# Masking the scores of a chunked recurrence with predicated copies alone

**Trace summary.** How to read it: one execution, slowest core, us unless ns; L and a number is a source line. 1 busy time by engine, 2 the same in 40 slices (tenths; PEclk the granted TensorE clock), 3 DMA queues, 4 the chain that set the end, 5 groups by cost and what they waited for, 6 DMA issues and landing times.

```text
span 885.3 us, 19370 instructions
## 1 busy us (share of the span) xinstructions
PE 844.1 (95%) x8368; PEld 707.2 (80%) x8368; DVE 502.5 (57%) x647; ACT 339.2 (38%) x662; POOL 113.8 (13%) x89
## 2 busy tenths in 40 slices
PE   3777999999999999999999999999999999999998
PEld 2444688777787777777888999999999999999997
DVE  5788686887887887884254633433433333333332
ACT  1452443624534524524344433333323323333332
POOL 3101133133133133131000000000000000000000
PEclk9988999999999999999999999999999999999999
DMA  9752240440441341300302001000000000000000
GB/s 342 274 142 64 52 115 26 91 112 29 91 109 33 91 101 40 91 26 20 161 0 107 1 1 36 1 1 36 1 1 31 6 1 23 14 0 13 22 0 36
DMA packets 12766, 51.81 MB, mean 59 GB/s; under 512 B 1792, under 2 KB 4864, under 8 KB 10960
## 3 DMA queue, kind: packets, MB, share of 16 engines
q1 hardware_dynamic: 12336, 48.63, 19.0%
q10 hardware_dynamic: 288, 1.84, 0.5%
q0 software_dynamic: 64, 0.20, 0.1%
HBM read 45.94 MB, written 4.72 MB: 57 GB/s over the span
## 4 chain that ended last, share of the span: by engine, by line
PE 78%; DVE 12%; issue 5%; ACT 2%; POOL 1%; DMA 1%; DVEq 0%; POOLq 0%; ACTq 0%
PE bank L869 23%; PE bank L669 18%; PE HB L889 11%; PE bank L682 6%; PE bank L889 6%; PE PT L889 6%; DVE X L482 5%; PE bank L756 2%; PE HB L302 2%; PE HB L321 2%; POOL abl L720 1%; PE HB L310 1%; DVE T L486 1%; PE PT L355 1%; DVE XR L565 1%
## 5 line engine op out<-in xcount | busy, mean ns | idle before, releaser
L1066 DVE SCALAR_TENSOR_TENSOR graw<-gt,bank 128x512 f32<-128x512 f32 x95 | 65.3, 688 | 179.9 <-ACT gt L973 179.9
L973 ACT ACTIVATE gt<-bank 128x512 f32<-128x512 f32 x95 | 56.9, 599 | 188.2 <-PE bank L869 188.2
L669 PE MATMUL bank<-xh,w12l 128*128 128x512 f32 x288 | 115.4, 401 | 0.0
L669 PE MATMUL bank<-xh,w12h 128*128 128x512 f32 x288 | 114.1, 396 | 0.0
L869 PE MATMUL bank<-zh,wil 128*128 128x512 f32 x288 | 114.0, 396 | 0.0
L869 PE MATMUL bank<-zl,wih 128*128 128x512 f32 x288 | 113.7, 395 | 0.0
L669 PE MATMUL bank<-xl,w12h 128*128 128x512 f32 x288 | 113.2, 393 | 0.0
L869 PE MATMUL bank<-zh,wih 128*128 128x512 f32 x288 | 111.9, 389 | 0.0
L1068 DVE TENSOR_TENSOR gl<-graw,gh 128x512 fp32r<-128x512 f32 x95 | 65.8, 693 | 66.3 <-ACT gh L977 66.3
L977 ACT ACTIVATE gh<-graw 128x512 fp32r<-128x512 f32 x95 | 60.0, 632 | 72.0 <-DVE graw L1066 72.0
L482 DVE TENSOR_TENSOR X<-X,T 128x1024 f32<-128x1024 f32 x60 | 83.1, 1385 | 2.5
(11 more groups left out here) (121 smaller groups left out, 1576.5 us busy)
## 6 DMA issues: line engine op xcount, KB each, us to landing
nrk<-in_rk SPq DMA_DIRECT2D x11, 768.0 KB, 6.9
X<-in_rkT SPq DMA_DIRECT2D x20, 384.0 KB, 7.1
nv<-in_vp SPq DMA_DIRECT2D x12, 512.0 KB, 4.1
out_y<-osb SPq DMA_DIRECT2D x24, 192.0 KB, 1.9
W<-in_wT SPq DMA_DIRECT2D x22, 192.0 KB, 3.6
w<-in_w3T SPq DMA_DIRECT2D x8, 512.0 KB, 8.3
w12raw<-in_w SPq DMA_DIRECT2D x3, 1024.0 KB, 8.8
wiraw<-in_w_in SPq DMA_DIRECT2D x1, 3072.0 KB, 10.0
```

The lines of the kernel that those rows point to most:

```text
L669: last = nc.tensor.matmul((pa if kind == "a" else pb)[:, :], lhs, (xh, xl, xh)[part][par][:, kk, :], start=(i == 0), stop=(i == UP // 2 - 1))
L973: nc.scalar.activation(gt[:], hb[f % 2][:, :], ACT.Relu, bias=3.0).then_inc(act_t, 1)
L1066: nc.vector.scalar_tensor_tensor(graw[:], gt[:], 6.0, hb[f % 2][:, :], ALU.min, ALU.mult).then_inc(dve_g, 1)
```

**Starting point.**

| What | Value |
|---|---|
| time, median of 3 | 886.88 us (886.46 to 887.46) |
| the profiled execution | 887.41 us, span 885.3 us |
| TensorE (PE) busy | 844.1 us, 95% of the span |
| VectorE (DVE) busy | 502.5 us, 57% |
| ScalarE (ACT) busy | 339.2 us, 38% |
| GpSimd (POOL) busy | 113.8 us, 13% |
| 30 to 64 us | PE 23.34, DVE 27.52, ACT 16.73 us busy of 34 |
| 64 to 98 us | PE 28.13, DVE 27.18, ACT 15.00 us busy of 34, granted clock 0.84 |
| 200 to 234 us | PE 33.30, DVE 27.77, ACT 14.99 us busy of 34, granted clock 1.00 |
| 234 to 268 us | PE 33.79, DVE 29.00, ACT 16.67 us busy of 34, granted clock 1.00 |
| 460 to 885 us | PE 421.90, DVE 158.65, ACT 145.71 us busy of 425 |

**Computes.**

```python
for t in range(S):
    cur = np.einsum('bhd,bhe->bhde', u[None] * kt, vt)
    y[:, :, t] = np.einsum('bhd,bhde->bhe', rt, state + cur)
    state = wt[:, :, :, None] * state + np.einsum('bhd,bhe->bhde', kt, vt)
x = y.transpose(0, 2, 1, 3).reshape(B * S, H * D)
x = ((x @ w1) * (x @ w2) @ w3) @ w_out
h = x @ w_in
out = (h * np.clip(h + 3.0, 0.0, 6.0) / 6.0) @ w_out2
```

**Patch.** The copy of all the first scores into AS on ScalarE is gone; VectorE now takes them by a predicated copy under a new mask (same block, not above the diagonal), placed at the head of its slot 1. The diagonal tile Dg, which ScalarE filled by 16 scaled copies of an identity pattern, is gone; the predicated copy of the diagonal reads the coefficients themselves, spread along the row. AS is set to zero once at the start. kGT no longer shares room with Dg and doesn't wait for it. GpSimd builds three masks instead of two, and the identity pattern `diag` no more.

```diff
-            pe.wait_ge(act_A, n + 1)
+            pe.wait_ge(dve_p, 2 * n + 1)
             pe_blocks(pe)
         elif slot == 3:
             pe.wait_ge(dve_up, n + 1)
-            pe.wait_ge(dve_p, n + 1)
+            pe.wait_ge(dve_p, 2 * n + 2)
             pe_keys(pe, n)
...
-    def diagonals(act, n, o):
-        if n == 0:
-            act.wait_ge(setup_pool, 1)
-        act.wait_ge(dve_coef, n + 1)
-        if n:
-            act.wait_ge(pe_S, n)
-        for j in range(o * Q, (o + 1) * Q):
-            last = nc.scalar.activation(Dg[:, j, :], diag[:], ACT.Copy, scale=coef[:, j:j + 1])
-        last.then_inc(act_dg, 1)
...
-        if slot == 0:
-            act.wait_ge(pe_L, 2 * n + 1)
-            if n:
-                act.wait_ge(pe_Y, n)
-            nc.scalar.activation(AS[:], HB[:].rearrange("s o (q t) -> s (o q) t", t=HALF), ACT.Copy).then_inc(act_A, 1)
-        elif slot == 1:
+        if slot == 1:
             copies(act, n, 2)
-            diagonals(act, n, 0)
         elif slot == 2:
-            diagonals(act, n, 1)
             if n + 1 < ROUNDS:
                 square(act, n + 1)
         elif slot == 3:
-            act.wait_ge(dve_dg, n + 1)
...
-        def take_blocks():
+        def take(level):
             e.wait_ge(setup_pool, 2)
-            e.wait_ge(pe_L, 2 * n + 2)
-            e.wait_ge(act_A, n + 1)
+            e.wait_ge(setup_dve, 1)
+            e.wait_ge(pe_L, 2 * n + level + 1)
+            if level == 0:
+                e.wait_ge(pe_Y, n)
             nc.vector.copy_predicated(
-                AS[:], mask[:, 0, :].unsqueeze(1).to_broadcast([P, 2 * Q, HALF]),
+                AS[:], mask[:, level, :].unsqueeze(1).to_broadcast([P, 2 * Q, HALF]),
                 HB[:].rearrange("s o (q t) -> s (o q) t", t=HALF)).then_inc(dve_p, 1)
 
         def take_diagonal():
-            e.wait_ge(act_dg, 2 * (n + 1))
-            e.wait_ge(dve_p, n + 1)
+            e.wait_ge(dve_coef, n + 1)
+            e.wait_ge(dve_p, 2 * n + 2)
             nc.vector.copy_predicated(
-                AS[:], mask[:, 1, :].unsqueeze(1).to_broadcast([P, 2 * Q, HALF]), Dg[:]).then_inc(dve_dg, 1)
+                AS[:], mask[:, 2, :].unsqueeze(1).to_broadcast([P, 2 * Q, HALF]), spread(coef[:], HALF)).then_inc(dve_dg, 1)
...
         elif slot == 1:
+            take(0)
             e.wait_ge(dve_u, 2 * n + 2)
-            e.wait_ge(pe_L, 2 * n + 1)
             ln.wait()
             nc.vector.tensor_tensor(outer(XR, 32), outer(X[n % 2], 32), over(rec32, 32), ALU.mult).then_inc(dve_R, 1)
...
         elif slot == 2:
-            take_blocks()
+            take(1)
...
+        nc.vector.memset(AS[:], 0.0).then_inc(setup_dve, 1)
         dve_round(dve, ln, 0, 0, -1, 0)
```

More of the change, by code:

```diff
@@ L151, in program @@
     SQ = room("SQ", [P, NQ], FP32)
-    mtmp = room("mtmp", [P, 2, 2, HALF], FP32, sq_at)
+    mtmp = room("mtmp", [P, 3, 2, HALF], FP32, sq_at)
     W = room("W", [P, NQ], FP32)
@@ L160, in program @@
     AS = room("AS", [P, 2 * Q, HALF], FP32)
-    Dg = room("Dg", [P, 2 * Q, HALF], FP32)
-    kGT = room("kGT", [P, Q, P], FP32, cursor[0] - 2 * Q * HALF * 4)
+    kGT = room("kGT", [P, Q, P], FP32)
     state = room("state", [P, NG, Q, 2 * HD], FP32)
@@ L165, in program @@
     dec = room("dec", [P, Q, 2 * HD], FP32)
-    diag = room("diag", [P, HALF], FP32)
     nrk = room("nrk", [P, 2, 2, GB, PAIRS * D], FP32)
@@ L171, in program @@
     coef = room("coef", [P, 2 * Q], FP32)
-    mask = room("mask", [P, 2, HALF], U8)
+    mask = room("mask", [P, 3, HALF], U8)
     assert cursor[0] <= nc.sbuf_usable_end, cursor[0]
@@ L221, in program @@
     wi_in, wo2_in = sem("wi_in"), [sem(f"wo2_in{q}") for q in range(4)]
-    setup_pool, dve_pad = sem("setup_pool"), sem("dve_pad")
+    setup_pool, setup_dve, dve_pad = sem("setup_pool"), sem("setup_dve"), sem("dve_pad")
     pe_L, pe_K, pe_turn, pe_Y, pe_S = (sem("pe_" + x) for x in ("L", "K", "turn", "Y", "S"))
@@ L227, in program @@
     pe_h, pe_g, pe_o = sem("pe_h"), sem("pe_g"), sem("pe_o")
-    act_sq, act_R, act_A, act_dg, act_K, act_x = (
-        sem("act_" + x) for x in ("sq", "R", "A", "dg", "K", "x"))
+    act_sq, act_R, act_K, act_x = (
+        sem("act_" + x) for x in ("sq", "R", "K", "x"))
     act_warm = sem("act_warm")
@@ L575, in bonus @@
             if m:
-                e.wait_ge(act_dg, 2 * m)
+                e.wait_ge(dve_dg, m)
             nc.vector.tensor_reduce(coef[:], nrk[:, 0].rearrange("t o b (p d) -> t (o b p) d", d=D),
@@ L1116, in _ @@
         lp.wait()
[L1117 to L1120, removed]
+        nc.gpsimd.affine_select(out=ident[:], in_=ident[:], compare_op=ALU.not_equal, fill=1.0, base=0,
+                                pattern=[[-1, P]], channel_multiplier=1).then_inc(setup_pool, 1)
         lp.inc(nc.gpsimd.memset(mtmp[:], 1.0))
[L1122 to L1127, removed]
+        inside, before, same = mtmp[:, 0], mtmp[:, 1], mtmp[:, 2]
+        for tile_, pattern, mult, op in (
+                (inside, [[HALF, 2], [1, HALF]], -1, ALU.is_gt),
+                (inside, [[-HALF, 2], [-8, 8], [0, 8]], 1, ALU.is_ge),
+                (before, [[HALF, 2], [8, 8], [0, 8]], -1, ALU.is_gt),
+                (before, [[-HALF, 2], [0, HALF]], 1, ALU.is_ge),
+                (same, [[HALF, 2], [1, HALF]], -1, ALU.is_ge),
+                (same, [[-HALF, 2], [-1, HALF]], 1, ALU.is_ge)):
             lp.wait()
-            lp.inc(nc.gpsimd.affine_select(out=tile_, in_=tile_, compare_op=op, fill=0.0, base=base,
+            lp.inc(nc.gpsimd.affine_select(out=tile_, in_=tile_, compare_op=op, fill=0.0, base=0,
                                            pattern=pattern, channel_multiplier=mult))
```

**After the run.** New time over old: 1.0040, so close to no change.

The changed kernel takes 889.97 us (median of 6 runs, 888.84 to 890.47) against 886.67 us before (885.42 to 887.46). The ratio is 1.0040, with a 95% interval of 1.0028 to 1.0052: 3.3 us slower. The profiled execution has a span of 888.0 us (885.3 before).

The account below looks back on a forecast made before the run. TensorE was taken as the limit from about 100 to 404 us; about 0.4 us on each of ten full rounds, 4 us, and nothing on the first two gave 890.5 us, range 885.0 to 896.0.

Parts of the forecast that it names:

- The main cause: VectorE, full rounds: an added predicated copy of about 1.32 us stands in front of the rescaling that TensorE waits for.
- the outcome that it set against its own: First two rounds shorten through the vanished diagonal wait and freed ScalarE, later slack absorbs the copy: near 884.5 us; faster 0.22.
- How much of the copy reaches TensorE: Before the second scores: all of 1.32 us without slack, about 0.5 us with 0.76 us slack; about 0.4 us per full round.
- still more slack: Some rounds before the second scores have slack beyond 0.76 us, read from VectorE's wait of 10.6 us over 8 rounds.
- The vanished wait for the diagonal tile: VectorE, after the second scores: 12.5 us of waiting over 10 rounds goes, mostly shortening nothing that TensorE waits for.
- Nothing in the first two rounds: First two rounds: the added copy and the vanished diagonal wait cancel, so no change in time.

**Why the prediction was right in its time and half right in its terms.**

The forecast was 890.5 us (885.0 to 896.0), slower; the kernel took 889.97 us. The main cause is the one it named. The predicated copy of the first scores (used inside a block) that was added to VectorE stands in front of the rescaling whose result TensorE waits for before the second scores (used between blocks). VectorE begins the copy at 264.39 us in one round and the rescaling 1.22 us later; in that round the second scores start 8.80 us after the first instead of 7.72. With only that copy given back to ScalarE, the kernel took 881.99 us instead of 889.97, and the full rounds shrank by 6.03 us; with the copy done twice it took 913.10 us. But the forecast's sum, 4 us in the full rounds and nothing in the first two, met the time by luck, because two errors cancelled: the profile shows 5.36 and -2.84 us. Of the outcome that it set against its own, about 884.5 us, one half came true: the first two rounds did become shorter, but the later slack didn't absorb the copy.

**How much of the copy reaches TensorE: mechanism right, size too small.** The forecast said that a round with no slack passes all of it on, that a round with 0.76 us of slack passes about 0.5 us on, and that some rounds have still more slack, so 0.4 us on average of the ten full rounds (2 to 11 of rounds 0 to 11). Measured: in rounds 5, 7, 9 and 11 TensorE's idle time before the second scores rose from about 0.2 us to 1.29 to 1.31 us, in rounds 3, 4, 6, 8 and 10 from nothing to 0.27 to 0.37 us. Together that is 5.9 us more idle time, and the nine rounds are 5.36 us longer, 0.6 us each. The mis-sized term is the count of rounds with still more slack. Before, from the end of the rescaling to the start of the second scores, there were 0.05 us in four of the ten full rounds, 0.71 to 0.77 us in five, and more (3.81 us) in round 2 alone. What each kind passed on was less than forecast, about 1.1 and 0.3 us: the copy starts before the product ahead of it ends and the rescaling starts before the copy ends (by 0.08 and 0.10 us in round 7), so not all of its 1.32 us is added. "Still more slack" had been read from tile AS, which gives 10.6 us of idle time in 8 rounds until the second scores. A tile's idle line adds up all engines. The list of waits of the kernel before parts it (us, times, longest):

```profile
DVE AS L492 <- PE HB L302: 5.6, 5, 2.7
...
ACT AS L443 <- PE HB L302: 5.0, 3, 2.3
```

The first row is VectorE's wait for the second scores, the second ScalarE's, almost half of the sum, and for the first scores at that. VectorE's part is 2.73 us in round 2, and 0.71 to 0.73 us in four rounds.

**The vanished wait for the diagonal tile: right.** VectorE had waited 12.5 us in all for the diagonal tile that ScalarE filled, 2.85 us of it in round 0 and 9.6 us in rounds 3 to 11. The forecast said that its end mostly shortens nothing that TensorE waits for. With the diagonal straight from the coefficients and the score copy left on ScalarE, the full rounds took 303.83 us against 304.50 before. That is 0.67 us for 9.6 us of VectorE's waiting.

**Nothing in the first two rounds: wrong in what was left out.** The forecast let the added copy and the vanished wait cancel there. Up to the transposes of the keys in round 1 the two parts of the change did cancel: these start at 62.81 us before and at 62.99 after, with the copy added alone at 64.21, with the diagonal tile gone alone at 60.55. (It wasn't VectorE's wait for the tile that counted in round 1, where there was none, but ScalarE's time for it; see the last paragraph of this part.) What the sum had no term for is TensorE's clock. TensorE before, from the second scores of round 1 on (start us, us, operation, idle time before it):

```profile
56.06 1.16 PE L302 MATMUL HB<-XR 48*64 48x64 f32 x64 [2.40 <-DVE XR L599]
57.15 1.56 PE L756 MATMUL bank<-wo_sb,w 128*128 128x384 f32 x4
62.81 1.94 PE L310 MATMUL HB<-ident,X 128*128 128x128 f32 x8 [4.10 <-DVE AS L492]
64.55 2.77 PE L756 MATMUL bank<-wo_sb,w 128*128 128x384 f32 x4
67.25 1.63 PE L321 MATMUL HB<-nv,kGT 64*64 64x64 f32 x64
```

and after:

```profile
57.63 1.99 PE L300 MATMUL HB<-XR 48*64 48x64 f32 x64 [2.79 <-DVE XR L580]
59.55 2.93 PE L737 MATMUL bank<-wo_sb,w 128*128 128x384 f32 x4
62.99 1.74 PE L308 MATMUL HB<-ident,X 128*128 128x128 f32 x8 [0.52 <-DVE AS L473]
64.56 1.46 PE L737 MATMUL bank<-wo_sb,w 128*128 128x384 f32 x4
65.95 1.16 PE L319 MATMUL HB<-nv,kGT 64*64 64x64 f32 x64
```

The granted clock of the same stretches (stretch, length, busy time and instructions, granted clock, DMA share, GB/s), before:

```profile
56.00:60.00 4.00, 2.65 (x68) 1.00 0.21 87
60.00:64.00 4.00, 1.19 (x6) 0.69 0.00 0
64.00:68.00 4.00, 4.00 (x36) 0.50 0.02 4
```

and after:

```profile
56.00:60.00 4.00, 2.37 (x65) 0.69 0.24 82
60.00:64.00 4.00, 3.48 (x9) 0.50 0.00 0
64.00:68.00 4.00, 4.00 (x79) 0.95 0.01 4
```

Both kernels fall to the lower of the two levels (0.50 is 1.2 GHz, 1.00 is 2.4 GHz) once in these 12 us; the kernel after had also run at 0.64 from 41 to 45 us, the kernel before at 1.00. Before, the clock fell during a wait of 4.10 us, and the slow time then lay on the transposes, folds and state matmuls that VectorE's next work waited for. After, it fell earlier, at the end of a wait of 2.79 us, and the slow time lay on folds that ran beside VectorE's own casts and copies, for which TensorE would have waited anyway. Four folds take 2.77 us in the one and 1.46 us in the other. From the keys of round 1 to the first scores of round 2 the kernel after needs 21.31 us instead of 23.26, and from there to the second scores 9.57 instead of 10.64, again with the low clock elsewhere (0.50 from 88 to 92 us before, 0.97 after): 3.0 us in all, less the 0.2 us that it came late. The Trainium skill, "TensorE: Matmul & The Clock Gate", Part 1, has TensorE's clock pass at half or full rate by how busy it has lately been; the levels of 0.50 and 1.00 in these rows, and a fall in or right behind a wait, agree.

The run with the diagonal tile back on ScalarE bears this out. Its keys in round 1 start at 64.21 us, 1.4 us later than before, yet its second scores in round 2 start 1.45 us earlier, because there too four folds take 1.46 us. All five traces can be put side by side, from the keys of round 1 on (us, and the granted clock of the first and the last stretch):

| kernel | keys to the end of the state matmuls | from there to the first scores of round 2 | first to second scores of round 2 |
|---|---|---|---|
| before | 6.07, clock 0.55 | 17.19 | 10.64, clock 0.71 |
| after | 4.12, clock 0.83 | 17.19 | 9.57, clock 0.79 |
| score copy back on ScalarE | 3.45, clock 1.00 | 17.17 | 10.49, clock 0.72 |
| diagonal tile back on ScalarE | 3.63, clock 1.00 | 17.19 | 10.23, clock 0.74 |
| copy done twice | 3.45, clock 1.00 | 17.18 | 10.71, clock 0.71 |

The middle stretch, in which TensorE is busy for 11.3 to 11.5 us, is the same in all. In the last one TensorE is busy throughout, and length times clock gives 7.55 to 7.60 us in every kernel; in the first it gives 3.3 to 3.6 us. So the saving behind the keys of round 1 is one of TensorE's clock and not of the masking work. That rests on one trace of each kernel; whether the clock falls at the same places in other executions, and why at these, isn't shown.

**What the diagonal part is worth alone.** With the copy left on ScalarE the kernel took 881.99 us, a ratio of 0.9945 to the kernel before. In its trace the keys of round 1 start at 60.55 us, 2.26 us earlier than before, as the small copies no longer stand before ScalarE's casts of the weights, which start at 55.25 us instead of 58.02. From there to the first scores of round 2 it needs 20.62 us instead of 23.26, with the folds at full clock as above. That kernel leaves out the masking above the diagonal inside a block; its predicated copies have the shape of those of the changed kernel and take as long (medians of 1328 and 1325 ns).

**What to carry to other kernels.**

Before work is moved to an engine, look for the instruction on that engine whose result the bounding engine waits for, and ask whether the new work stands before or after it in program order. Here 1.3 us in front of it cost up to 1.1 us a round, and 9.6 us of waiting removed behind it gave 0.67 us in the same nine rounds. Read slack per engine from the list of waits, and round by round, since a tile's idle line adds up engines; and where TensorE isn't full, compare granted clocks before a difference is put down to the work that was moved.

**What was not expected of the hardware.**

A second extra copy cost much more than the first. In the kernel with the copy done twice, the granted clock fell in or right behind three of TensorE's four waits of 2.6 us before the second scores (0.74 and 0.58 in the two stretches of 5 us that hold the end of one of them and what followed). Two of these falls made their rounds grow by 4.38 and 3.42 us instead of the 1.07 to 1.54 us of the others, and the third fell behind the last round's second scores, where the rest of the kernel took 3.2 us more. Waits of 1.3 us, as in the changed kernel, left it at 1.00 in every stretch of 34 us from 98 to 404 us.

VectorE's predicated copy of 128x1024 floats takes the same time from PSUM (median 1322 ns) and from 16 coefficients spread along the row (1324 ns).
